# Six seams of a long convolution and two expert layers: last period, weight loads, start of TensorE, inner spectrum, last group, weight splits

## The edit

- In the last period the eight up-units of layer 2 stand in places 3 to 10, one behind another, with a lag of 3.
- The loads of the raw weights 0 and 1 are issued behind all loads of the forward table (`f_ring`) of h = 1.
- VectorE writes a block of zeros at the start, and TensorE multiplies it six times ahead of its first wait; ScalarE makes one ReLU whose result nobody reads, ahead of its first wait for the network's weights.
- In h = 0 the hidden spectra of groups 0 and 1 are made right behind `step1`, ahead of its last waits, and the hidden spectra then run two groups ahead of `step2`; the spare products there are left out.
- The product of the last group of `step2` is made and added in two halves of the channels, both on VectorE; `step3` waits for the first half, and in its middle for the second. There are 5 spare products in this seam, not 8.
- The copies of the weights to their high parts are cut in halves, four of them moved into `step3` of h = 1; the low parts of matrices 0, 1 and 2 are made ahead of the first gated tile.

```diff
@@ -285,7 +285,9 @@
     ratio, at = carve(big, 128, at, LOW)
     net_end = at
     high_rows, at = carve(big, A, at, RING, FO, PB)
+    unread, at = carve(big, A, at, PB)
     assert at <= XV_AT[0][0]
+    zeros, _ = carve(big, 128, HID_AT, 128)
     decay = big[:, W2_AT:W2_AT + 2]
     w2bd, at = carve(big, 128, W2_AT + 2, D)
     assert at <= BIG
...
@@ -366,6 +371,8 @@
 
         q = k % RING if h else 2 * (k % 2) + 1
         return q, used["s2", h][q] + (k // RING if h else k // 2)
+
+    PARTS = [slice(0, HC // 2), slice(HC // 2, HC)]
 
     def combine_p(tensor_tensor, k, h, half):
 
@@ -514,12 +521,10 @@
         load_u(1, 7)
 
         stage_done(sp, "s4", 0)
-        for k in range(NG - 2):
+        for k in range(NG):
             load_f(1, k)
         for m in range(2):
             load_w(m)
-        for k in range(NG - 2, NG):
-            load_f(1, k)
 
         p_made(sp, 1)
         stage_done(sp, "s2", 1)
@@ -553,7 +558,7 @@
         def split_low(m, part):
 
             cols = slice(part * DFF // SPLITS, (part + 1) * DFF // SPLITS)
-            pool.wait_ge(w_hi_made[m], 1)
+            pool.wait_ge(w_hi_made[m], part + 1)
             nc.gpsimd.tensor_tensor(w_lo[m][:, cols], w_raw[m][:, cols],
                                     w_hi[m][:, cols].bitcast(F32), ALU.subtract).then_inc(w_split[m], 1)
 
@@ -571,14 +576,14 @@
                 stage_done(pool, "s2", 0)
                 for i in range(PIECES):
                     make_u(1, i)
-        for part in range(SPLITS):
-            split_low(0, part)
+        for m in range(3):
+            for part in range(SPLITS):
+                split_low(m, part)
         pool.wait_ge(x_t_in[0], 3 * 16)
         nc.gpsimd.tensor_tensor(mlp["stage"][:, :], mlp["xy_tile"][0][:, :], mlp["x_tile"][0][:, :], ALU.mult)\
             .then_inc(staged, 1)
-        for m in range(1, 4):
-            for part in range(SPLITS):
-                split_low(m, part)
+        for part in range(SPLITS):
+            split_low(3, part)
 
     @block.scalar
     def _(act):
@@ -592,16 +597,20 @@
                                             ACT.Relu, scale=ratio[0:A, n * PB + j:n * PB + j + 1])
             last.then_inc(high_made[s], 1)
 
-        def make_hi(m):
-
+        def make_hi(m, part):
+
+            cols = slice(part * DFF // SPLITS, (part + 1) * DFF // SPLITS)
             act.wait_ge(w_in_dma[m], 16)
-            nc.scalar.copy(w_hi[m][:, :], w_raw[m]).then_inc(w_hi_made[m], 1)
-
-        HI_AT, FIRST_HI_AT = {0: 0, 2: 1, 5: 2, 8: 3}, 7
+            nc.scalar.copy(w_hi[m][:, cols], w_raw[m][:, cols]).then_inc(w_hi_made[m], 1)
+
+        S3_HI_AT, FIRST_HI_AT = {4: (0, 0), 6: (0, 1), 9: (1, 0), 11: (1, 1)}, 7
+        HI_AT = {0: (2, 0), 1: (2, 1), 5: (3, 0), 6: (3, 1)}
         act.dma_start(big[0:128, net_at:net_end], net).then_inc(net_in, 16)
         act.dma_start(t1[:, :, :].rearrange("p k w -> p (k w)"), fwd1).then_inc(tables_in, 16)
         act.dma_start(t3[:, :], inv3).then_inc(tables_in, 16)
         act.dma_start(big[0:128, W2_AT:W2_AT + 2 + D], out_net[:, 0:2 + D]).then_inc(w2_in, 16)
+        act.wait_ge(h_zero, 1)
+        nc.scalar.activation(unread, H[:, 0, LOW:ODD], ACT.Relu)
         act.wait_ge(net_in, 16)
         for n in range(NCH):
             relu_high(n)
@@ -625,6 +634,21 @@
                 nc.scalar.copy(HID[:, k * FG:(k + 1) * FG, :],
                                slot[q][:, 0, 0:FG * B].rearrange("p (f b) -> p f b", f=FG)).then_inc(free[q], 1)
 
+            def copy_last_h():
+                k = NG - 1
+                q, n = product_slot(k, h)
+                act.wait_ge(full[q], n + 1)
+
+                if h == 1:
+                    before, n = product_slot(k - 2, h)
+                    act.wait_ge(free[before], n + 1)
+                to = h_spec[:, k % 2]
+                nc.scalar.copy(to[:, 1:3], s2_parts(q)[:, 0]).then_inc(last_copied, 1)
+                act.wait_ge(last_copied, h + 1)
+                for part, cols in enumerate(PARTS):
+                    nc.scalar.activation(to[:, 0, cols], to[:, 2, cols], ACT.Copy, scale=-1.0)\
+                        .then_inc(part_negated[part], 1)
+
             def copy_h(k):
                 q, n = product_slot(k, h)
                 act.wait_ge(full[q], n + 1)
@@ -635,15 +659,18 @@
                 b = k % 2
                 spec, to = s2_parts(q)[:, 0], h_spec[:, b]
                 nc.scalar.copy(to[:, 1:3], spec).then_inc(h_copied[b], 1)
-                act.wait_ge(h_copied[b], 2 * (h * P_USES[b] + k // 2) + 1)
+                act.wait_ge(h_copied[b], 2 * (h * H_USES[b] + k // 2) + 1)
                 nc.scalar.activation(to[:, 0], to[:, 2], ACT.Copy, scale=-1.0).then_inc(h_copied[b], 1)
 
             if h == 0:
                 copy_hidden(0)
-            for k in range(NG):
-                if h == 0 and k + 1 < NG:
-                    copy_hidden(k + 1)
+                copy_hidden(1)
+            for k in range(NG - 1):
                 copy_h(k)
+                if h == 0 and k + 2 < NG:
+                    copy_hidden(k + 2)
+            copy_last_h()
+            act.wait_ge(p_rest, h + 1)
 
             for k in range(N3):
                 q, c4 = k % RING, slice(4 * k, 4 * k + 4)
@@ -655,11 +682,13 @@
 
                     act.wait_ge(free[(k - 2) % RING], used["s3", h][(k - 2) % RING] + (k - 2) // RING + 1)
                 nc.scalar.copy(im_copy[:, k % 2], im.rearrange("p c w -> p w c")).then_inc(im_copied, 1)
+                if h == 1 and k in S3_HI_AT:
+                    make_hi(*S3_HI_AT[k])
 
             for g in range(JG - h * LATE):
                 q = g % RING
                 if h == 1 and g in HI_AT:
-                    make_hi(HI_AT[g])
+                    make_hi(*HI_AT[g])
                 if h == 1 and g == FIRST_HI_AT:
                     act.wait_ge(staged, 1)
                     nc.scalar.copy(mlp["in_hi"][0][:, :], mlp["stage"][:, :]).then_inc(x1_hi, 1)
@@ -669,6 +698,7 @@
     @block.vector
     def _(dve):
 
+        nc.vector.memset(zeros, 0.0).then_inc(zeros_made, 1)
         for n in range(NCH):
             s, i = n % RING, n // RING
             low = flat[s][0:A, 0:PB * 2 * FO].rearrange("p (j e o) -> p e o j", j=PB, e=2)[:, 0]
@@ -690,21 +720,34 @@
                 else:
                     step1_odd(k, h, copy, negate).then_inc(free[q], 1)
 
-            for k in range(NG):
+            for k in range(NG - 1):
                 b, (q, _) = k % 2, product_slot(k, h)
-                n = h * P_USES[b] + k // 2
+                n = h * H_USES[b] + k // 2
                 spec, h_of = s2_parts(q)[:, 1], h_spec[:, b]
                 dve.wait_ge(h_copied[b], 2 * n + 1)
 
-                after(dve, p_done[b], n)
+                after(dve, p_done[b], h * P_USES[b] + k // 2)
                 nc.vector.tensor_tensor(by_re[:, b], spec[:, 0:1].to_broadcast([B, 2, HC, FG]), h_of[:, 1:3], ALU.mult)
                 dve.wait_ge(h_copied[b], 2 * n + 2)
                 nc.vector.tensor_tensor(by_im[:, b], spec[:, 1:2].to_broadcast([B, 2, HC, FG]), h_of[:, 0:2], ALU.mult)\
                     .then_inc(free[q], 1)
 
-            last, n = product_slot(NG - 1, h)
-            dve.wait_ge(free[last], n + 1)
-            combine_p(nc.vector.tensor_tensor, NG - 1, h, (NG - 1) % 2)
+            k = NG - 1
+            b, (q, _) = k % 2, product_slot(k, h)
+            dve.wait_ge(p_done[b], h * P_USES[b] + k // 2)
+            for part, cols in enumerate(PARTS):
+                spec, h_of = s2_parts(q)[:, 1][:, :, cols], h_spec[:, b][:, :, cols]
+                re, im = by_re[:, b][:, :, cols], by_im[:, b][:, :, cols]
+                shape = [B, 2, HC // 2, FG]
+                dve.wait_ge(last_copied, h + 1)
+                nc.vector.tensor_tensor(re, spec[:, 0:1].to_broadcast(shape), h_of[:, 1:3], ALU.mult)
+                dve.wait_ge(part_negated[part], h + 1)
+                done = nc.vector.tensor_tensor(im, spec[:, 1:2].to_broadcast(shape), h_of[:, 0:2], ALU.mult)
+                made = free[q] if part else part_made
+                done.then_inc(made, 1)
+                dve.wait_ge(made, product_slot(k, h)[1] + 1 if part else h + 1)
+                to = P[h][:, cols, :, k * FG:(k + 1) * FG].rearrange("p c r f -> p r c f")
+                nc.vector.tensor_tensor(to, re, im, ALU.add).then_inc(p_rest if part else p_done[b], 1)
 
             for k in range(N3):
                 q, c4 = k % RING, slice(4 * k, 4 * k + 4)
@@ -760,6 +803,9 @@
                                           t3[:, r * (LOW + 1):r * (LOW + 1) + W3], start=True, stop=True)
             mm.then_inc(full[q], 1)
 
+        pe.wait_ge(zeros_made, 1)
+        for _ in range(6):
+            nc.tensor.matmul(slot[RING - 1][0:B, 1, 0:128], zeros[:, 0:B], zeros, start=True, stop=True)
         pe.wait_ge(net_in, 16)
         for n in range(NCH):
             hidden_layer(n)
@@ -773,12 +819,6 @@
             for k in range(N1[h]):
                 step1(k, h)
 
```

(40 more changed lines are left out.)

## What the kernel has to compute

```python
h_filt = (np.maximum(pos_emb @ w1, 0.0) @ w2) * np.exp(-0.01 * pos)[:, None]
u = x * v
Uf, Hf = np.fft.rfft(u, n=2 * S, axis=1), np.fft.rfft(h_filt, n=2 * S, axis=0)
attn = x * np.fft.irfft(Uf * Hf, n=2 * S, axis=1)[:, :S]
h = attn @ moe_w_in
y = np.maximum(h, 0.0) ** 2 @ moe_w_out
h = y @ moe2_w_in
out = (h * (1.0 / (1.0 + np.exp(-1.702 * h)))) @ moe2_w_out
```

## The kernel as it stood

| What | Value |
|---|---|
| median of three runs | 1424.43 us |
| the profiled execution, its own time | 1425.94 us |
| its span in the profile | 1423.0 us |
| TensorE busy | 1406.5 us, 99% of the span |
| ScalarE, VectorE, GpSimd busy | 999.8, 851.6, 191.3 us |
| granted clock of TensorE, mean | 0.999 |
| granted clock, 262 to 268 us | 0.84 |
| first product of the hidden layer | 3.99 us |
| last VectorE work on it, first product of `step1` | 20.93 us, 22.18 us |
| end of `step2` to start of `step3`, h = 0 | 137.33 us to 140.37 us |
| the same, h = 1 | 270.50 us to 273.55 us |
| last copy of the result (L1024) begins | 1420.09 us |

### One profiled run, no edit

One profiled execution on the slowest core, in us unless ns is written; L12 is line 12 of the kernel. 1 busy time (PEld: TensorE's weight loads), 2 busy tenths in 40 slices (PEclk: granted clock), 3 DMA queues, 4 the chain that ended last, 5 costly groups with the idle time before them and its releaser, 6 DMA issues.

```text
span 1423.0 us, 22637 instructions
## 1 busy us (share of the span) xinstructions
PE 1406.5 (99%) x8376; PEld 1392.2 (98%) x8376; DVE 851.6 (60%) x1085; ACT 999.8 (70%) x1415; POOL 191.3 (13%) x157
## 2 busy tenths in 40 slices
PE   8999999999999999999999999999999999999998
PEld 8999999999999999999999999999999999999997
DVE  5744526637666666666666666666666666666664
ACT  6655345455877777777777777777777777777775
POOL 5545535333000000000000000000000000000000
PEclk9999999999999999999999999999999999999999
DMA  8254353642000000000000000000000000000000
GB/s 249 62 152 120 85 158 100 184 131 56 0 19 19 18 18 18 18 18 18 18 18 18 18 18 18 18 18 18 18 18 18 18 18 18 18 18 18 6 7 12
DMA packets 32646, 63.75 MB, mean 45 GB/s; under 512 B 3964, under 2 KB 24876, under 8 KB 32348
## 3 DMA queue, kind: packets, MB, share of 16 engines
q1 hardware_dynamic: 32064, 62.76, 15.2%
q10 hardware_dynamic: 540, 0.42, 0.1%
HBM read 50.38 MB, written 6.39 MB: 40 GB/s over the span
## 4 chain that ended last, share of the span: by engine, by line
PE 95%; DMA 2%; ACT 1%; DVE 1%; issue 0%; SPq 0%; ACTq 0%
PE ps L1051 25%; PE ps L1053 25%; PE ps L1052 25%; PE ps L749 5%; PE ps L759 4%; PE ps L797 3%; PE ps L803 3%; PE ps L416 2%; PE ps L787 2%; DMA f_ring<-in_inv 1%; ACT big L591 1%; DMA f_ring<-in_fwd 0%; PE ps L730 0%; DVE act_lo L1039 0%; PE ps L737 0%
## 5 line engine op out<-in xcount | busy, mean ns | idle before, releaser
L1039 DVE TENSOR_TENSOR act_lo<-act_f,act_hi 128x832 fp32r<-128x832 f32 x480 | 490.0, 1031 | 125.7 <-ACT act_hi L995 117.5
L1051 PE MATMUL ps<-in_hi,w_hi 128*128 128x416 f32 x960 | 336.9, 351 | 3.1 <-ACT act_hi L995 1.3
L1051 PE MATMUL ps<-act_hi,w_hi 128*128 128x416 f32 x960 | 338.5, 353 | 0.8 <-DVE act_lo L1039 0.8
L1052 PE MATMUL ps<-act_lo,w_hi 128*128 128x416 f32 x960 | 336.2, 350 | 0.0
L1053 PE MATMUL ps<-act_hi,w_lo 128*128 128x416 f32 x960 | 336.0, 350 | 0.0
L1053 PE MATMUL ps<-in_hi,w_lo 128*128 128x416 f32 x960 | 335.6, 350 | 0.0
L1052 PE MATMUL ps<-in_lo,w_hi 128*128 128x416 f32 x960 | 335.0, 349 | 0.0
L1037 DVE CAST act_hi<-act_f 128x832 fp32r<-128x832 f32 x240 | 144.7, 603 | 291.8 <-ACT act_f L990 291.8
L985 ACT ACTIVATE relu<-ps 128x832 f32<-128x832 f32 x240 | 208.1, 867 | 130.1 <-PE ps L1053 125.9
L992 ACT ACTIVATE act_f<-ps 128x832 f32<-128x832 f32 x240 | 207.3, 864 | 105.5 <-PE ps L1053 105.5
L990 ACT ACTIVATE act_f<-relu 128x832 f32<-128x832 f32 x240 | 216.1, 900 | 23.4 <-DVE act_lo L1039 1.7
(11 more groups left out here) (66 smaller groups left out, 1146.9 us busy)
## 6 DMA issues: line engine op xcount, KB each, us to landing
f_ring<-in_fwd SPq DMA_DIRECT2D x52, 240.0 KB, 2.7
big<-in_inv SPq DMA_DIRECT2D x26, 338.0 KB
big<-in_x_by_channel SPq DMA_DIRECT2D x16, 390.0 KB
big<-in_v_by_channel SPq DMA_DIRECT2D x16, 390.0 KB
x_tile<-in_x_by_tile SPq DMA_DIRECT2D x30, 208.0 KB, 2.7
xy_tile<-big SPq DMA_DIRECT2D x60, 104.0 KB, 2.5
out<-yT SPq DMA_DIRECT2D x30, 208.0 KB, 1.9
big<-in_pos_by_pair SPq DMA_DIRECT2D x15, 208.0 KB, 4.9
```

The costliest lines, as they stand in the source:

```text
L1039: nc.vector.tensor_tensor(lo[:, :, :], f[:, :, :], hi[:, :, :].bitcast(F32), ALU.subtract)\
L1051: nc.tensor.matmul(to, w_hi[w][:, cols], hi, start=first, stop=False)
L1052: nc.tensor.matmul(to, w_hi[w][:, cols], lo, start=False, stop=False)
```

## On the chip

The edit saved 0.84% of the run time.

| | before | after |
|---|---|---|
| median, 11 runs each | 1424.93 us | 1412.82 us |
| range | 1421.7 to 1434.65 us | 1411.15 to 1424.31 us |
| ratio after to before, 95% interval | | 0.9916 (0.9889 to 0.9943) |
| the profiled execution, its own time | 1425.94 us | 1423.75 us |
| its span in the profile | 1423.0 us | 1421.9 us |

The account below looks back on a forecast made before the run. TensorE, 99% busy, sets the time in every stage, so only its waits and spare products can be won. Seam gains sum to 11.2 us, less about 1 for new waits: 1414.0 us, range 1411.0 to 1417.5.

Parts of the forecast that it names:

- the 1 us taken off for new waits: Allowance against the summed gains: about 1 us lost to new small waits.
- Weights behind tables: TensorE's table wait of 2.1 us goes, plus 1.6 us lost by three series after it at lower clock: 3.7 us.
- Start: Before the first transform: ReLU table load ahead of the data 1.3 us; with the clock raised by zeros, 1.8 us together.
- Hidden spectra between the transforms: Seam from first spare product to first spectrum, 67.29 to 68.77 us: useful work fills it, 1.5 us.
- Last group by halves: Last-group seam: half of VectorE's 0.69 us operations and of 0.33 us idle leaves the path; 1.0 us, twice, 2.0 us.
- Last period: Waits for act_hi, in_lo and last act_lo, about 2.9 us, fall to 0.7 us: 2.2 us gained.
- Splits: Making low parts of the weights earlier: nothing waited for them, so 0 us.
- The danger I named: Raw weights late for copies in the inverse transform; ScalarE stalls, TensorE's clock falls: 1430 us; chance of slower 0.02.

## Review

### Why the prediction was right

I forecast 1414.0 us (1411.0 to 1417.5) as a sum of seams, since TensorE was busy for 99% of the span and no needed product was removed. The kernel fell from 1424.93 to 1412.82 us. **The cause is that TensorE's waits and fillers between stages went, 12.6 us by the two traces, in six places, the two largest being the weights that stood ahead of a table (4.0 us) and the last period (3.4 us);** each of these two was put back alone and cost 3.1 and 3.2 us by the medians of undisturbed runs, those without the long stretch of lower clock told of at the end (4.08 and 3.40 us by the traces). Some 1.6 us of the 12.6 are a lower clock that the profiled execution of the kernel before had and many others had not: between undisturbed executions of both kernels (16 before, 7 after, all with a mean clock of 1.000) the median span fell by 11.0 us, from 1421.7 to 1410.7.

The mechanism was right, but that the forecast sum of 11.2 us comes so near is in part luck. Two terms were too small (the last period by 1.2 us, the splits by 1.0), one was too large (the last group by 0.6), one holds a loss of clock that not every execution has, and the 1 us taken off for new waits met 0.4. (1424.43 - 11.2 + 1 gives 1414.2, not 1414.0.)

- **Weights behind tables: forecast 3.7 us, measured 4.0 in the profiled executions.** Before, TensorE waited 2.1 us for the last table but one, behind 2 MB of weights in the queue, and then ran at a lower granted clock, 0.84 over 6 us and 0.81 over the next 4, a loss of 1.7 us. With the order put back alone the profiled execution had a wait of 2.16 us, the 4 us from 274 us on had a clock of 0.57 (most of it at 1.2 instead of 2.4 GHz), and the stretch took 53.15 instead of 49.07 us. So over 40% of what a 2 us wait cost there was clock. In other executions the clock did not fall: 16 of 31 of the kernel before, and three of the four undisturbed ones with the order put back, have a mean of 1.000, where such a loss would leave 0.999. These three were still 2.3 to 3.7 us slower than the changed kernel's median. The order makes the wait; whether the clock falls behind it changes from one execution to the next, and I had counted on it. The Trainium skill, "TensorE: Matmul & The Clock Gate", "Why this matters for your kernels", advises to have no idle gaps over about 3 us between bursts; here the clock fell behind a gap of 2.16 us, and the measurement decides.
- **Start: forecast 1.8 us, measured 1.87.** The load of ScalarE's table (1.28 us) stood between the first chunk and a stage that ScalarE paces. Without the products of zeros, and with the early table load, the stage ended at 20.71 us, against 20.32 in the profile after and 22.19 before: 1.48 us come from the table load and 0.39 us from the zeros. These are single executions; the six profiled ones with the zeros ended the stage between 19.89 and 20.52 us, so the second share is 0.2 to 0.8 us. "ScalarE: Activation LUTs", "What ACT_TABLE_LOAD costs", of the Trainium skill gives about 1283 ns for the load, and the trace has 1.28 us.
- **Hidden spectra between the transforms: forecast 1.5 us, measured 1.31, less 0.42.** Two spectra fill the seam. But since they now run two groups ahead, one needs its table earlier than the queue brings it, behind the loads of x and v by the order of issue; TensorE waits 0.4 us there, and the stretch to the end of the group products grew from 68.87 to 69.29 us. I had not named this wait; it is the kind for which I took off about 1 us.
- **Last group by halves: forecast 2.0 us for both halves of the channels, measured 0.72 each, 1.44.** I took half an operation to cost half of 0.69 us. It took 0.42 us in the timeline, 0.34 to 0.45 from one start to the next, and VectorE began 0.08 us later behind ScalarE's copy. From that copy to the first inverse transform it was 2.73 us and is 2.01.
- **Last period: forecast 2.2 us, measured 3.40.** I counted the waits alone, 2.9 us less one of 0.7 that I left in. The period shortened by more, from 23.09 to 19.69 us: four waits of 2.9 us became one of 0.5 us, and each cost 0.23 to 0.27 us that no wait shows. (The next matmul would have started 0.16 us before the end from which a wait is counted, and the one behind the wait's matmul starts 0.26 to 0.30 us later instead of 0.19.) Counted from start to start, the waits cost 3.9 us and a hold-up too short to be listed 0.2 us before, and 0.8 us after. With the old last period put back alone the stretch was 23.09 us again.
- **Splits: forecast 0, measured 1.0. This step was wrong.** I had said that nothing waited for the low parts of the weights, which GpSimd makes. That was true of the low parts themselves, but before the change TensorE waited 0.7 us for a VectorE copy out of PSUM behind two operations that took 1.02 and 3.09 us instead of 0.59 and 1.03, because GpSimd was splitting weights just then. The wait and the 0.2 us that no wait shows make up the 1.0 us. With GpSimd's splits of two more matrices put back behind the first tile, VectorE's subtraction took 3.07 us instead of 1.03 and TensorE waited 1.6 us; the clock fell behind this wait as well (0.72 over 6 us), and the stretch grew by 3.4 us. The copy from PSUM itself kept its 0.58 us. By the Trainium skill, "SBUF — State Buffer", "SBUF: two separate sides", VectorE and GpSimd share one pair of ports under an exclusive lock, which a VectorE operation needs when it has two SBUF inputs against a GpSimd one that reads SBUF, or runs in a 2-port perf mode; the subtraction has two such inputs and the PSUM copy has none, so the trace agrees for these two. The conversion has one SBUF input and slowed down as well; that it ran in such a mode no row here shows.
- **The danger I named did not come.** The weights, loaded later, reached ScalarE in time: the first inverse transform of h1 took 28.79 us before and after, with four more copies in it.

What stays open: some executions are 9 to 16 us longer, before (6 of 31 and 2 of 11, from 1433.03 us) and after (3 of 11 and 3 of 10, from 1421.7 us), and six of 10 with the weights put back ahead of the tables. In the changed kernel's two profiled ones TensorE waited 1.6 to 2.0 us for a table of the second inverse transform and then ran at a granted clock of 0.50 for 17 to 20 us; from 168 to 184 us, ahead of it, the DMA moved 209 and 212 GB/s. In the profile before and in one undisturbed execution with the old last period it moved 229 and 227 GB/s, and the wait was 0.3 and 0.4 us. With two table loads put ahead of x and v there were still 2 of 10, 7 us longer. A wait alone isn't enough: an execution without the products of zeros waited 1.77 us at the same place and kept a clock of 1.0. What decides whether the clock falls behind such a wait was not found. Nothing measured says that the change made this or mended it.

### What to carry to other kernels

When one engine is busy throughout, list its waits and its filler work at each seam and price each by what it does to the time behind it, too: the clock after a wait, and the first instruction that starts with nothing to overlap with. Compare the mean clock of the profiled execution with that of the others before counting on the first. An engine that nobody waits for can still cost time: look at the durations of the other engines' operations while it runs. A term for "half of an operation" should be taken from a row of that size, not halved.

### What the hardware showed that I had not expected

- Waits of 1.56 to 2.16 us were followed by the lower clock for 3 to 20 us in which TensorE was busy almost throughout, and a wait of 1.77 us at one of the same places was followed by none.
- VectorE's operations with SBUF operands took up to 3 times as long beside GpSimd's subtractions (1.03 to 3.07 us), GpSimd's own 2.37 us became 2.45 on average with the splits put back (14.68 us for six), and 2.59 in the kernel before (15.54 us for six).
- The same loads in the same order moved at 199 to 217 GB/s in five profiled executions, which then waited 1.56 to 2.16 us for the table, and at 221 to 235 GB/s in two others, which waited 0.3 and 0.4 us (windows of 4 us from 168 to 184 us).
